# The first MLP in chunks of 2, 4, 4 and 2 token tiles instead of 4, 4 and 4

**Profile.** The page is one execution under the profiler, slowest core; times in us unless marked ns, Lnnn a source line. Parts: engine busy times, 40 slices in busy tenths (PEclk is TensorE's granted clock), DMA queues, the critical chain, the costliest instruction groups (busy, mean ns, idle before and its releaser), DMA issues.

```text
span 639.4 us, 8566 instructions
## 1 busy us (share of the span) xinstructions
PE 618.9 (97%) x3168; PEld 522.7 (82%) x3168; DVE 227.3 (36%) x528; ACT 246.4 (39%) x551; POOL 183.8 (29%) x181
## 2 busy tenths in 40 slices
PE   2999999999999999999999999999999999999997
PEld 2889788888888888888888888788888888888886
DVE  6388635343435343423231111863122212221112
ACT  2789565545454645443454444511011111111110
POOL 4234234353434343333777766500000000000000
PEclk9999999999999999999999999999999999999999
DMA  6443443332333232223455445100000100010001
GB/s 132 100 116 88 107 120 99 84 99 83 99 83 101 81 104 66 73 72 84 128 142 146 144 144 143 60 0 1 1 0 1 66 0 0 0 66 1 1 0 66
DMA packets 81589, 46.38 MB, mean 73 GB/s; under 512 B 39952, under 2 KB 72208, under 8 KB 81552
## 3 DMA queue, kind: packets, MB, share of 16 engines
q1 hardware_dynamic: 81552, 45.89, 26.1%
HBM read 42.73 MB, written 3.15 MB: 72 GB/s over the span
## 4 chain that ended last, share of the span: by engine, by line
PE 90%; DVE 4%; ACT 2%; issue 2%; DMA 1%; POOL 1%; DVEq 0%; SPq 0%; ACTq 0%
PE ps L524 27%; PE ps L526 26%; PE ps L525 26%; PE ps L616 4%; PE ps L594 3%; ACT probs L879 1%; PE ps L743 1%; PE ps L534 1%; PE ps L546 1%; PE ps L540 1%; POOL w_lo_a L475 1%; DVE probs L1163 1%; DMA limits<-in_n_local 1%; DMA stage<-in_moe_w_ch 0%; DVE qT_lo L1173 0%
## 5 line engine op out<-in xcount | busy, mean ns | idle before, releaser
L475 POOL TENSOR_TENSOR w_lo_a<-stage,w_hi_a 128x512 fp32r<-128x512 f32 x94 | 121.9, 1317 | 199.7 <-ACT w_hi_a L845 199.7
L524 PE MATMUL ps<-xT_hi,w_hi_a 128*128 128x512 f32 (+1 forms) x240 | 96.5, 402 | 0.9 <-DVE xT_lo L1227 0.5
L524 PE MATMUL ps<-w_hi_a,hT_hi 128*128 128x512 f32 x232 | 94.0, 405 | 0.0
L526 PE MATMUL ps<-xT_hi,w_lo_a 128*128 128x512 f32 (+1 forms) x240 | 93.8, 391 | 0.0
L525 PE MATMUL ps<-xT_lo,w_hi_a 128*128 128x512 f32 (+1 forms) x240 | 93.4, 389 | 0.0
L526 PE MATMUL ps<-w_hi_a,hT_lo 128*128 128x512 f32 x232 | 90.8, 392 | 0.0
L525 PE MATMUL ps<-w_lo_a,hT_hi 128*128 128x512 f32 x232 | 90.6, 390 | 0.0
L999 ACT ACTIVATE hT_hi<-ps 128x512 fp32r<-128x512 f32 x36 | 21.5, 598 | 170.2 <-PE ps L526 170.2
L1324 DVE SCALAR_TENSOR_TENSOR hT_lo<-ps,hT_hi 128x512 fp32r<-128x512 f32 x36 | 24.9, 692 | 149.4 <-ACT hT_hi L999 149.4
L1242 DVE SCALAR_TENSOR_TENSOR hT_lo<-ps,hT_hi 128x512 fp32r<-128x512 f32 x48 | 33.2, 691 | 120.7 <-ACT hT_hi L915 120.7
L915 ACT ACTIVATE hT_hi<-ps 128x512 fp32r<-128x512 f32 x48 | 28.7, 598 | 113.5 <-PE ps L526 113.5
(11 more groups left out here) (111 smaller groups left out, 975.0 us busy)
## 6 DMA issues: line engine op xcount, KB each, us to landing
stage<-in_moe_w_ch SPq DMA_DIRECT2D x120, 256.0 KB, 2.9
q_raw<-in_q SPq DMA_DIRECT2D x12, 256.0 KB, 3.2
k_raw<-in_k SPq DMA_DIRECT2D x12, 256.0 KB, 3.3
vt<-in_v SPq DMA_DIRECT2D x12, 256.0 KB, 3.2
out<-x SPq DMA_DIRECT2D x12, 256.0 KB, 2.1
stage<-in_moe_w_tok SPq DMA_DIRECT2D x6, 256.0 KB, 2.8
gain<-in_moe_g_ln SPq DMA_DIRECT2D x1, 256.0 KB, 4.4
limits<-in_n_global SPq DMA_DIRECT2D x1, 1.0 KB, 2.5
```

The lines of the kernel that those rows point to most:

```text
L475: nc.gpsimd.tensor_tensor(w_lo(u), stage[:, u % 3, :], w_hi(u).bitcast(F32), ALU.subtract).then_inc(split, 1)
L524: pe.matmul(dst, a_hi, b_hi, start=first, stop=False)
L526: return pe.matmul(dst, a_lo, b_hi, start=False, stop=last)
```

**Timings so far.**

| | before |
|---|---|
| Time, median of 3 (us) | 641.04 |
| Span of the profiled execution (us) | 639.4 |
| TensorE busy | 618.9 us, 97% |
| ScalarE busy | 246.4 us, 39% |
| VectorE busy | 227.3 us, 36% |
| GpSimd busy | 183.8 us, 29% |
| HBM read | 42.73 MB |

**Reference program.**

```python
x = attention(q, k, v)                  # heads joined: (2, 768, 512)
xn = (x - mu) / np.sqrt(var + 1e-06) * g_ln
x = x + np.maximum(xn @ w_ch1, 0.0) @ w_ch2          # 512 -> 2048 -> 512
h = np.maximum(x.transpose(0, 2, 1) @ w_tok1, 0.0) @ w_tok2
u = x + h.transpose(0, 2, 1)
out = u + np.maximum(u @ m2_w_ch1, 0.0) @ m2_w_ch2   # 512 -> 1536 -> 512
```

**Modification.** The first MLP takes its tiles in four chunks instead of three. Eight attention steps fewer run alone (11 instead of 19). The number of rounds grows from 48 to 64; in the 16 of the first chunk and the 16 of the last, `hidden1` has 256 columns in each matmul and `outward1` has two tiles. 32 weight units more are loaded and split, 158 in all, and the number of units split ahead of the first round is 6 instead of 8. `splits_in` is as it was; its bound `ROOM` follows `ALONE` and becomes 38. The ReLUs, the scale of the normalisation and the sums are cut to the chunk's size.

```diff
-    ALONE = CT * PAIRS + 3
-    ROUNDS = NCH * NF1
+    SIZES = (CT // 2,) + (CT,) * (NCH - 1) + (CT // 2,)
+    STARTS = [sum(SIZES[:i]) for i in range(len(SIZES) + 1)]
+    CHUNKS = len(SIZES)
+    ALONE = SIZES[0] * PAIRS + 3
+    ROUNDS = CHUNKS * NF1
...
-    AHEAD = 8
+    AHEAD = 6
     ROOM = STEPS - ALONE + 1
...
-            units = mlp_units(w1_v, w2_v, NF1) * NCH + [wt1_v[j] for j in range(3)] + \
+            units = mlp_units(w1_v, w2_v, NF1) * CHUNKS + [wt1_v[j] for j in range(3)] + \
...
-                    mm = three(pe, ps[:, H_BANK, :], w_hi(u)[:, cols], w_lo(u)[:, cols],
-                               xT_hi[:, c % 2, a, :], xT_lo[:, c % 2, a, :], a == 0, a == KC - 1)
+                    mm = three(pe, ps[:, H_BANK, 0:SIZES[c] * P], w_hi(u)[:, cols], w_lo(u)[:, cols],
+                               tokens(xT_hi, c, a), tokens(xT_lo, c, a), a == 0, a == KC - 1)
...
-            def outward1(r, tiles):
+            def outward1(r, half):
                 c, f = r // NF1, r % NF1
+                n_tiles = SIZES[c]
+                tiles = range(half * n_tiles // 2, (half + 1) * n_tiles // 2)
...
-                nc.scalar.activation(hT_hi[:, r % 2, :], ps[:, H_BANK, :], ACT.Relu).then_inc(one.h_hi_ready, 1)
+                cols = slice(0, SIZES[r // NF1] * P)
+                nc.scalar.activation(hT_hi[:, r % 2, cols], ps[:, H_BANK, cols], ACT.Relu).then_inc(one.h_hi_ready, 1)
...
-                for _ in range(splits_in(r)):
-                    split_hi(next(units))
+                for u in islice(units, splits_in(r)):
+                    split_hi(u)
```

More of the change, by code:

```diff
@@ L14 @@
 from contextlib import ExitStack
+from itertools import islice
 import concourse.bass as bass
@@ L57, in build @@
     TURN = TT - CT - 1
-    assert C == UNIT and W == 2 * P and TT % CT == 0 and NF1 == CT * PAIRS and UNITS_TOK + UNITS2 <= RING + EXTRA
-    assert AHEAD + 2 * ROUNDS + ROUNDS - ROOM <= UNITS1 + UNITS_TOK + UNITS2 <= AHEAD + 3 * ROUNDS - ROOM + TT - 4
+    assert C == UNIT and W == 2 * P and TT % CT == 0 and UNITS_TOK + UNITS2 <= RING + EXTRA
+    assert UNITS1 + UNITS_TOK + UNITS2 <= AHEAD + 3 * ROUNDS - ROOM + TT - 4
+    assert STARTS[-1] == TT and CHUNKS % 2 == 0
     with ExitStack() as ctx:
@@ L149, in o_bank, with chunk_of, parity, tokens @@
         def o_bank(n):
-            return 2 if n < CT and n % 2 else O_BANK
+            return 2 if n < SIZES[0] and n % 2 else O_BANK
         def e_bank(g):
             return (3, H_BANK)[alone_extras.index(g) % 2] if g < ALONE else T_BANK
+        def chunk_of(n):
+            return max(c for c in range(CHUNKS) if STARTS[c] <= n)
+        def parity(c):
+            return (c + 1) % 2
+        def tokens(t, c, a):
+            return t[:, parity(c), a, 0:SIZES[c] * P]
+        def x_turned(t, n):
+            c = chunk_of(n)
+            return xt_tile(t, parity(c), n - STARTS[c])
         def slot_of(u):
@@ L182, in extra_of @@
             elif g == ALONE - 1:
-                kind, n = "x", CT - 1
+                kind, n = "x", SIZES[0] - 1
             else:
@@ L514, in _ @@
                 else:
-                    for _ in range(splits_in(g - ALONE)):
-                        split_lo(next(units))
+                    for u in islice(units, splits_in(g - ALONE)):
+                        split_lo(u)
             for u in units:
@@ L603, in values @@
                     pe.wait_ge(v_loaded[n % 3], 16 * (n // 3 + 1))
-                    last = n - 2 if n < CT else n - 1
+                    last = n - 2 if n < SIZES[0] else n - 1
                     if last >= 0:
@@ L673, in hidden1 @@
                 if f == 0:
-                    pe.wait_ge(one.xT_lo_ready, CT * (c + 1))
+                    pe.wait_ge(one.xT_lo_ready, STARTS[c + 1])
                 if r == 0:
@@ L695, in outward1 @@
                 for t in tiles:
-                    if f == 0 and c > 0:
-                        pe.wait_ge(one.u_ready, (c - 1) * CT + t + 1)
+                    if f == 0 and c > 0 and t < SIZES[c - 1]:
+                        pe.wait_ge(one.u_ready, STARTS[c - 1] + t + 1)
                     cols = slice(t * P, (t + 1) * P)
@@ L703, in outward1 @@
                         mm.then_inc(acc_done, 1)
-                    elif t == CT - 1:
+                    elif t == n_tiles - 1:
                         mm.then_inc(one.o_done, 1)
@@ L723, in _ @@
                 if r >= 1:
-                    outward1(r - 1, range(CT // 2))
+                    outward1(r - 1, 0)
                 if g + 1 < STEPS:
@@ L727, in _ @@
                 if r >= 1:
-                    outward1(r - 1, range(CT // 2, CT))
+                    outward1(r - 1, 1)
                 if g < STEPS:
@@ L836, in split_hi @@
                     if pos == 2 * NF1 - 1:
-                        act.wait_ge(acc_done, CT * (c + 1))
+                        act.wait_ge(acc_done, STARTS[c + 1])
                     elif pos == 0 or pos % 2:
@@ L861, in x_hi @@
                 act.wait_ge(one.xc_turned, n + 1)
-                nc.scalar.copy(xt_tile(xT_hi, (n // CT) % 2, n % CT), ps[:, bank, :].rearrange("p (a c) -> p a c", a=KC)
+                nc.scalar.copy(x_turned(xT_hi, n), ps[:, bank, :].rearrange("p (a c) -> p a c", a=KC)
                                ).then_inc(one.xT_hi_ready, 1)
@@ L985, in _ @@
                     act.wait_ge(newton_step, 5 * (r // NF1) + 1)
-                    nc.scalar.activation(newton[:, 1, :], newton[:, 0, :], ACT.Sqrt).then_inc(std_ready, 1)
+                    cols = slice(0, SIZES[r // NF1])
+                    nc.scalar.activation(newton[:, 1, cols], newton[:, 0, cols], ACT.Sqrt).then_inc(std_ready, 1)
             def turned_hi(L, n0, j, par):
@@ L1220, in center_tile @@
                                        ALU.subtract, ALU.mult).then_inc(one.xc_ready, 1)
-                if n % CT == CT - 1:
-                    V.tensor_scalar(newton[:, 0, :], moments[:, n - CT + 1:n + 1, 1], 1e-6, None, ALU.add
+                if n + 1 in STARTS:
+                    first = STARTS[chunk_of(n)]
+                    V.tensor_scalar(newton[:, 0, 0:n + 1 - first], moments[:, first:n + 1, 1], 1e-6, None, ALU.add
                                     ).then_inc(newton_step, 1)
@@ L1226, in x_lo @@
                 dve.wait_ge(one.xT_hi_ready, n + 1)
-                V.tensor_tensor(xt_tile(xT_lo, (n // CT) % 2, n % CT), ps[:, bank, :].rearrange("p (a c) -> p a c", a=KC),
-                                xt_tile(xT_hi, (n // CT) % 2, n % CT).bitcast(F32), ALU.subtract
+                V.tensor_tensor(x_turned(xT_lo, n), ps[:, bank, :].rearrange("p (a c) -> p a c", a=KC),
+                                x_turned(xT_hi, n).bitcast(F32), ALU.subtract
                                 ).then_inc(one.xT_lo_ready, 1)
@@ L1241, in relu_lo @@
                 dve.wait_ge(one.h_hi_ready, r + 1)
-                V.scalar_tensor_tensor(hT_lo[:, r % 2, :], ps[:, H_BANK, :], 0.0, hT_hi[:, r % 2, :].bitcast(F32),
+                cols = slice(0, SIZES[r // NF1] * P)
+                V.scalar_tensor_tensor(hT_lo[:, r % 2, cols], ps[:, H_BANK, cols], 0.0, hT_hi[:, r % 2, cols].bitcast(F32),
                                        ALU.max, ALU.subtract).then_inc(one.h_lo_ready, 1)
@@ L1247, in scale_of @@
                 base = 5 * c
+                tiles, cols = slice(STARTS[c], STARTS[c + 1]), slice(0, SIZES[c])
                 dve.wait_ge(std_ready, c + 1)
-                V.reciprocal(newton[:, 2, :], newton[:, 1, :]).then_inc(newton_step, 1)
+                V.reciprocal(newton[:, 2, cols], newton[:, 1, cols]).then_inc(newton_step, 1)
                 dve.wait_ge(newton_step, base + 2)
-                V.tensor_tensor(newton[:, 2, :], newton[:, 2, :], newton[:, 0, :], ALU.mult).then_inc(newton_step, 1)
+                V.tensor_tensor(newton[:, 2, cols], newton[:, 2, cols], newton[:, 0, cols], ALU.mult).then_inc(newton_step, 1)
                 dve.wait_ge(newton_step, base + 3)
-                V.tensor_tensor(newton[:, 2, :], newton[:, 2, :], newton[:, 1, :], ALU.add).then_inc(newton_step, 1)
+                V.tensor_tensor(newton[:, 2, cols], newton[:, 2, cols], newton[:, 1, cols], ALU.add).then_inc(newton_step, 1)
                 dve.wait_ge(newton_step, base + 4)
-                V.tensor_scalar(newton[:, 1, :], newton[:, 2, :], 0.5, None, ALU.mult).then_inc(newton_step, 1)
+                V.tensor_scalar(newton[:, 1, cols], newton[:, 2, cols], 0.5, None, ALU.mult).then_inc(newton_step, 1)
                 dve.wait_ge(newton_step, base + 5)
-                V.reciprocal(rstd[:, c * CT:(c + 1) * CT], newton[:, 1, :]).then_inc(rstd_ready, 1)
+                V.reciprocal(rstd[:, tiles], newton[:, 1, cols]).then_inc(rstd_ready, 1)
                 dve.wait_ge(rstd_ready, c + 1)
             def sum_chunk(c):
-                for n in range(c * CT, (c + 1) * CT):
+                for n in range(STARTS[c], STARTS[c + 1]):
                     dve.wait_ge(acc_done, n + 1)
```

(10 more changed lines are left out.)

**Estimate beforehand.** The prediction took TensorE to bound the first MLP, with weight units setting the last chunk's rounds. It summed 641.0 - 1 (gaps) + 2.5 (narrow matmuls) + 35 (last chunk) + 0.5 (first chunk) = 678 us, range 664 to 688.

**Effect.** The kernel now needs 7.5% more time.

The changed kernel took 689.25 us (688.68 to 692.13, 4 runs) where the kernel before took 641.12 us beside it: a ratio of 1.0753, 95% interval 1.0728 to 1.0778. It is slower by 48.1 us, and above the top of the predicted range.

The account below looks back on a forecast made before the run.

Parts of the forecast that it names:

- weights as the limit of the last chunk: Last chunk: three weight units a round, split ahead of the next ReLU, make fifteen rounds 5.1 instead of 2.7 us; 35 counted.
- The other way that the prediction named: Last chunk: ReLUs slip through ahead of late units, TensorE never waits, 639.5 us; faster and same had 0.02 each.
- The round trip of three stage buffers: Last chunk: landing 2.9, cast 0.62, subtraction 1.32 and hand-overs about 0.25 us make 5.1 us for three units.
- its floor: Low end of the range, 664 us: faster landings, with GpSimd alone limiting a last-chunk round at 3 x 1.32 us.
- The first chunk at 0.5 us: First chunk: rounds with attention take about 5 us and need two units, loads just keep up; 0.5 us allowed.
- its ceiling: High end of the range, 688 us: stalls in the first chunk.
- Little gain at the front: Eight attention steps moved under the first MLP: TensorE was busy 19.61 of 20 us there, so at most 1 us gained.
- Narrow matmuls at 2.5 us: First MLP: 384 matmuls of 256 columns take 46.1 us against 43.6 for 192 wide ones, 2.5 us more.

**Why the prediction was wrong.**

The prediction was 678 us, range 664 to 688; the time was 689.3. The change made the kernel 48.1 us slower, 641.1 to 689.3 us, because it made 32 of the rounds of the first MLP half as long on TensorE while two fixed jobs beside each round kept their length. In the last chunk the job is three weight units through load, cast and subtraction: with that chunk's weights kept in SBUF instead of loaded again the kernel took 26.5 us less. In the first chunk it is the copying of turned tiles out of a PSUM bank that TensorE needs again: with banks of their own for them it took 14.2 us less. Both repairs together gave 647.6 us. The failed step is the first chunk, priced at 0.5 us; it cost 14.2.

- **The direction, and weights as the limit of the last chunk: right.** The prediction said that three units a round, done by ScalarE ahead of the next ReLU, would set the round. With all weights reloaded the ReLUs of that chunk came 4.88 us apart on average, and in a round read from the trace each of the three casts waited 0.4 to 1.1 us for its load and the ReLU waited for the third cast; with the weights kept, most came 2.82 us apart. The other way that the prediction named, ReLUs slipping through ahead of late units for a time of 639.5 us, did not happen, and even the repaired versions stayed at 644.8 us or more.
- **The size of that term: too large.** It said 5.1 us for a round and 35 us in all. The round was 4.88 us. And the first interval of the chunk still holds the second half of a wide round (4.2 us even with the weights kept), so it had little to lose. The chunk lost 29.2 us between its ReLUs (73.25 against 44.08), and 2.9 us of that came back behind the last ReLU, where TensorE then waited 2.5 us for the token mixing. The net cost was 26.5 us, 8.5 less than the 35. Three stretches of 3.4 us at the lower clock also fall in this chunk; the rounds outside them still took 4.8 us on average, so they are not what sets it. The excess here hid part of the miss in the first chunk: the total looks nearer than its parts, and that is luck.
- **The round trip of three stage buffers: right.** 2.9 us to land, 0.62 to cast, 1.3 to subtract, and 0.25 us for hand-overs that no row gave, were said to hold three units to 5.1 us; it was 4.88. A fourth buffer alone took 15.6 us off, about 13.5 of them in the last chunk by the traces, and left 3.98 us a round, where GpSimd, at 3 x 1.29 us, is the limit that the prediction had named as its floor. The Trainium skill ("DMA: Bandwidth & Descriptors", Anatomy of one DMA) gives a transfer issued by GpSimd a fixed cost of about 2 us besides its bytes, and by its fit 256 KB would take an estimated 2.6 us. The loads here are issued by SyncE and landed in 2.8 us (median; 2.9 before), slightly more.
- **The first chunk at 0.5 us: this is the step that failed.** The prediction asked only whether the loads keep up there, at about 5 us a round. They did: with a fourth stage buffer alone that chunk was still 93.1 us long, and 3.1 of the 3.4 us between that and 96.5 are the clock of one round. The wait was another one, visible in the code of the kernel before: the turned q, k and x tiles share a PSUM bank with the turned probabilities. Copying q out of it takes ScalarE 1.18 us and VectorE 1.39 us. A wide round puts 12 x 0.227 = 2.7 us of hidden matmuls in between, and the kernel before shows no wait there; a narrow one puts 1.43 us in between, and TensorE waited 1.8 to 2.2 us four times. With banks apart the chunk took 82.2 instead of 96.5 us, which is 5.1 us a round, and the kernel 14.2 us less. The range had named stalls in the first chunk as its ceiling, but with 10 us for them and no wait to go with it.
- **The clock was left out.** In the first chunk, behind a wait of 1.60 and one of 2.17 us, the granted clock stood at 1.2 GHz for 6.8 us and narrow matmuls ran 0.21 us apart. That round took 9.46 us. In the trace of the kernel with four stage buffers, which has the same two waits but the full clock, it took 6.32, and without the shared bank 3.94. So the lower clock cost 3.1 us of the 14.3 and does not follow such waits every time. The Trainium skill ("TensorE: Matmul & The Clock Gate", What's actually happening) says that the clock has two levels, 1.2 and 2.4 GHz, and goes to the lower one when the engine is idle; the traces show both levels, and the drop after waits of about 2 us in two of three kernels that have them.
- **Little gain at the front: right, and it was none.** The prediction gave 1 us for gaps that the moved steps leave. The first ReLU came at 53.8 instead of 75.4 us, and 1.3 us of that is the shorter first hidden pass, so the eight steps alone had taken 20.3 us, 2.54 each. Under the MLP they cost about the same again: with both repairs the time from the first to the last ReLU is 27.7 us longer than before, and an estimated 5.1 us of that are the additional MLP matmuls in it (at 0.12 and 0.227 us each) and 2.4 us are waits, one of them 1.6 us long, which leaves 20.2 us. TensorE was already busy in both places, so there was nothing to hide.
- **Narrow matmuls at 2.5 us: right.** Cutting 384 wide ones of the kernel before into 768 cost 4.9 us; the change has half as many.
- **What is left when both stalls are gone: 6.3 us.** The narrow matmuls are 2.4 of it. TensorE's wait of 2.5 us at the start of the token mixing is the next part: the last ReLUs come so fast that ScalarE's four copies for the mixing stand behind them. Making those copies earlier and moving one small VectorE operation gave 644.8 us. The remaining 3.6 us are the narrow matmuls and, by subtraction, 1.2 us that no run separates. The profiled execution of that kernel was only 1.8 us over the kernel before (641.2 against 639.4), but it is the fastest of its seven, and it began faster in a stretch that the edits do not touch: its attention matmuls of 256 columns start 0.12 us apart from 25 us on, where those of the kernel before start 0.21 us apart until about 29.6 us. The full clock that the profile of the kernel before shows throughout thus holds only from about 30 us on, and the medians, 3.6 us apart, are the fairer measure. A wait of 2.1 us for a q tile before the first round stands in that trace and, with 2.0 us, in the one with the earlier copies alone, but not with both repairs alone; whether it comes with the edits is open.

So the change could not have won as it was meant to act: even repaired, it moves eight steps in which TensorE hardly waited, and pays 384 narrow matmuls for it.

**What to carry to other kernels.**

Halving a chunk halves only what scales with it: list every job that is done once per round (weight units, copies out of a shared bank, statistics) and set its length against the shorter round, in each chunk by itself, before pricing the gain. A wait can be just covered, so that the trace shows no idle time for it, and the code names it all the same; ask of every shared PSUM bank what work stands between its two uses. And overlapping a stage brings nothing where the engine that bounds the kernel is busy in it already.

**What the runs showed of the hardware.**

Float32r matmuls of 256 columns start 0.12 us apart although each weight load is recorded with 0.19 us: the loads overlap. Two of them cost 0.24 us against 0.227 for one of 512. At the lower clock the same matmuls start 0.21 us apart.

VectorE and GpSimd hold each other up. From the timeline of the kernel with both repairs (the last chunk's weights kept, banks of their own for the turned tiles):

```profile
119.58 2.95 POOL L500 TENSOR_TENSOR w_lo_a<-stage,w_hi_a 128x512 fp32r<-128x512 f32 x2 [0.55 <-ACT w_hi_a L879]
...
119.84 1.58 DVE L1255 SCALAR_TENSOR_TENSOR xc<-x,moments,gain 128x512 f32<-128x512 f32 x1
...
121.34 1.22 DVE L1259 TENSOR_SCALAR newton<-moments 128x4 f32<-128x4 f32 x1
```

The first VectorE operation takes 0.75 us in most other places and the second, on four elements a partition, 0.16 us. The second ends at 122.56, when GpSimd's pair of subtractions ends (122.53); that pair took 2.95 us, where two subtractions alone take 2 x 1.29. The Trainium skill ("SBUF — State Buffer", SBUF: two separate sides) describes a port pair that one of the two engines holds for a whole instruction while the other is blocked, among other cases when a VectorE operation has two inputs in SBUF, as the first one here has, and GpSimd reads SBUF; the trace agrees. With the small operation moved behind the low ReLU TensorE's wait in that round fell from 1.6 to 0.5 us.
